# Experts' hidden layer: high and low row halves as one 448-column operand, halves joined by three engines

## The edit

The row tiles have 112 rows instead of 120. The high and the low half of an expert's rows lie side by side in one tile, and a high weight block multiplies both in one matmul of 448 columns; its sums go to columns 0 to 223 (high rows) and 224 to 447 (low rows) of one bank. The low weight block multiplies the high rows (224 columns) into columns 0 to 223. A hidden block thus has eight matmuls. ScalarE copies the second half of the bank to SBUF, then writes the rectified high half; VectorE adds the first half of the bank to the copy; GpSimd rectifies the sum and subtracts the high half, which gives the low half. TensorE's order becomes hidden(f), outward(f-2), with three buffers for the halves. GpSimd does its new work between its gathers and scatters.

```diff
-ROWS = 120
+ROWS = 112
...
-        exh = [sb(f"exh{i}", [P, KD, 2 * P], F32R, region2) for i in range(2)]
-        exl = [sb(f"exl{i}", [P, KD, 2 * P], F32R, region2) for i in range(2)]
+        exm = [sb(f"exm{i}", [P, KD, 2, 2 * P], F32R, region2) for i in range(2)]
+        exh, exl = [[exm[i][:, :, z, :] for i in range(2)] for z in range(2)]
         eh = sb("eh", [P, 4, 2 * P], F32R, region2)
-        ehh, ehl = [[eh[:, 2 * z + i, :] for i in range(2)] for z in range(2)]
         ys = [sb(f"ys{i}", [P, DM], F32, region2) for i in range(2)]
         gy = [sb("gy0", [P, ROW], F32, region2)]
         lg = sb("lg", [P, 2, E], F32, region2)
+        third = sb("third", [P, 2, 2 * P], F32R, region2)
+        crossed = [sb(f"crossed{i}", [P, CAP], F32, region2) for i in range(SLOTS)]
         sb("behind_turned", [P, BEHIND], F32, region2)
         gy.append(sb("gy1", [P, ROW], F32, region2))
         gt = sb("gt", [P, 2 * NB, P], F32, region2)
         rows_of = (gx, gy)
+        ehh, ehl = [[eh[:, 2 * z + i, :] for i in range(2)] + [third[:, z, :]] for z in range(2)]
...
+        def crossed_psum(f):
+
+            return bank[:, H_BANK + f % 2, CAP:2 * CAP]
+
+        def both_halves(par, k):
+
+            return exm[par][:, k, :, :].rearrange("p z (t r) -> p z t r", r=P)[:, :, :, 0:ROWS]
...
+            def low_hidden(x, f, high, low):
+
+                pool.wait_ge(sum_ready, (x - 1) * NF2 + f + 1)
+                if not isinstance(x, int):
+                    nc.gpsimd.tensor_tensor(score[:, 0:1], score[:, 0:1], score[:, 0:1], ALU.subtract)
+                nc.gpsimd.tensor_scalar(crossed[f % SLOTS][:, :], crossed[f % SLOTS][:, :], 0.0, None,
+                                        ALU.max).then_inc(positive, 1)
+                pool.wait_ge(positive, (x - 1) * NF2 + f + 1)
+                nc.gpsimd.tensor_tensor(
+                    slots(low), crossed[f % SLOTS][:, :].rearrange("p (t r) -> p t r", r=ROWS),
+                    slots(high).bitcast(F32), ALU.subtract).then_inc(ehl_ready, 1)
+
+            def low_part(x, first, last):
+                for f in range(first, last):
+                    low_hidden(x, f, ehh[f % SLOTS], ehl[f % SLOTS])
+
+            def low_last(x, first, last):
+                for f in range(first, last):
+                    low_hidden(x, f, last_hidden(f, 0), last_hidden(f, 1))
...
+                gather(3)
+                for x in range(1, E):
+                    part = low_part if x < E - 1 else low_last
+                    part(x, 0, 2)
+                    scatter(x - 1)
+                    part(x, 2, 6)
                     if x < E - 3:
                         gather(x + 3)
-                    scatter(x)
+                    part(x, 6, NF2)
...
             def hidden(x, par, f):
                 pe.wait_ge(ewl_ready, x * NF2 + f + 1)
                 if f >= 2:
-                    pe.wait_ge(ehl_ready, x * NF2 + f - 1)
-                at = 0
-                for w, z in split_terms:
-                    for k in range(KD):
-                        last = mm(hidden_psum(f),
-                                  expert_bufs(par)[w][:, f, k * P:(k + 1) * P], slots((exh, exl)[z][par][:, k, :]),
-                                  start=(at == 0), stop=(at == 3 * KD - 1))
-                        at += 1
+                    pe.wait_ge(sum_ready, (x - 1) * NF2 + f - 1)
+                high, low = expert_bufs(par)
+                for k in range(KD):
+                    mm(bank[:, H_BANK + f % 2, 0:2 * CAP].rearrange("p (z t r) -> p z t r", z=2, r=ROWS),
+                       high[:, f, k * P:(k + 1) * P], both_halves(par, k), start=(k == 0), stop=False,
+                       skip_group_check=True)
+                    last = mm(hidden_psum(f), low[:, f, k * P:(k + 1) * P], slots(exh[par][:, k, :]),
+                              start=False, stop=(k == KD - 1), skip_group_check=True)
                 last.then_inc(eh_psum, 1)
 
             def outward(x, par, f):
                 pe.wait_ge(ehl_ready, x * NF2 + f + 1)
                 for t in range(2):
                     for n, (w, z) in enumerate(split_terms):
-                        last = mm(bank[:, Y_BANK + t, 0:DM], (ehh, ehl)[z][f % 2][:, t * P:(t + 1) * P],
+                        last = mm(bank[:, Y_BANK + t, 0:DM], (ehh, ehl)[z][f % SLOTS][:, t * P:(t + 1) * P],
                                   expert_bufs(par)[w][:, f, KD * P:],
                                   start=(f == 0 and n == 0), stop=(f == NF2 - 1 and n == 2))
                     if f == NF2 - 1:
                         last.then_inc(y_psum, 1)
 
-            def expert(x, par):
+            def expert(x, par, first=False):
                 pe.wait_ge(exl_ready, x * 2 + 2)
                 for f in range(NF2):
                     hidden(x, par, f)
                     if f == 1:
                         pe.wait_ge(y0_ready, x)
                         pe.wait_ge(y1_ready, x)
-                    if f:
-                        outward(x, par, f - 1)
-                outward(x, par, NF2 - 1)
+                    if f >= 2:
+                        outward(x, par, f - 2)
+                    if f == 3 and first:
+                        pe.wait_ge(eh_set, 2)
+                for f in range(NF2 - 2, NF2):
+                    outward(x, par, f)
 
...
             def last_expert(x):
                 pe.wait_ge(exl_ready, x * 2 + 2)
                 for f in range(NF2):
                     hidden(x, 1, f)
                     if f == 1:
                         pe.wait_ge(y0_ready, x)
                         pe.wait_ge(y1_ready, x)
-                    if f:
-                        pe.wait_ge(ehl_ready, x * NF2 + f)
-                        outward_tile(x, f - 1, 0)
+                    if f >= 2:
+                        pe.wait_ge(ehl_ready, x * NF2 + f - 1)
+                        outward_tile(x, f - 2, 0)
                 outward_tile(x, 0, 1)
+                pe.wait_ge(ehl_ready, x * NF2 + NF2 - 1)
+                outward_tile(x, NF2 - 2, 0)
+                outward_tile(x, 1, 1)
                 pe.wait_ge(ehl_ready, x * NF2 + NF2)
                 outward_tile(x, NF2 - 1, 0)
-                for f in range(1, NF2):
+                for f in range(2, NF2):
                     outward_tile(x, f, 1)
...
             def expert(x, par, more, rows_at=5):
                 for f in range(NF2):
                     act.wait_ge(eh_psum, x * NF2 + f + 1)
-                    nc.scalar.activation(slots(ehh[f % 2]), hidden_psum(f),
+                    copy(crossed[f % SLOTS][:, :], crossed_psum(f))
+                    nc.scalar.activation(slots(ehh[f % SLOTS]), hidden_psum(f),
                                          ACT.Relu).then_inc(ehh_ready, 1)
...
+            def add_crossed(x, f):
+                dve.wait_ge(ehh_ready, x * NF2 + f + 1)
+                V.tensor_tensor(crossed[f % SLOTS][:, :], bank[:, H_BANK + f % 2, 0:CAP], crossed[f % SLOTS][:, :],
+                                ALU.add).then_inc(sum_ready, 1)
+
             def expert(x, par, more, late=False):
                 for f in range(NF2):
-                    dve.wait_ge(ehh_ready, x * NF2 + f + 1)
-                    V.scalar_tensor_tensor(out=slots(ehl[f % 2]), in0=hidden_psum(f), scalar=0.0,
-                                           in1=slots(ehh[f % 2]).bitcast(F32), op0=ALU.max,
-                                           op1=ALU.subtract).then_inc(ehl_ready, 1)
+                    add_crossed(x, f)
...
+                V.memset(third[:, :, :].rearrange("p z (t r) -> p (z t) r", r=P)[:, :, ROWS:].bitcast(F32),
+                         0.0).then_inc(eh_set, 1)
```

More of the change, by code:

```diff
@@ L40 @@
 BLOCK = 32
-BEHIND = 2520
+BEHIND = 1336
+SLOTS = 3
 SPARES = 5
@@ L359, in bass_linear_attention_mlp_moe @@
         eh_set = sem("eh_set")
+        sum_ready = sem("sum_ready")
+        positive = sem("positive")
         y_psum = sem("y_psum")
@@ L791, in first_pass @@
                 n = read_passes(pool)
-                for x in range(E - 1):
+                gather(3)
[4 more added lines that the diff above has]
+                    part(x, 2, 6)
                     if x < E - 3:
                         gather(x + 3)
-                    scatter(x)
+                    part(x, 6, NF2)
                 return n
@@ L825, in experts @@
                         gather_next(x, base, par)
+                        low_part(x, 0, NF2)
                         scatter_by_copy(x, par)
@@ L829, in experts @@
                     if par:
+                        low_last(x, 0, NF2)
                         pool.wait_ge(y0_ready, x + 1)
@@ L1307, in _ @@
             pe.wait_ge(eh_set, 1)
-            expert(1, 1)
+            expert(1, 1, True)
             n = read_passes(pe)
```

## What the kernel has to compute

```python
def _moe2_ref(x, w_gate, w1, w2):          # x: 1536 x 512, w1: 8 x 512 x 1024, w2: 8 x 1024 x 512
    logits = x @ w_gate
    expert_idx = np.argmax(logits, axis=1)
    ...
    for e in range(E):
        mask = expert_idx == e
        xe = x[mask]
        h = np.maximum(xe @ w1[e], 0.0)
        ye = h @ w2[e]
        out[mask] = gate_w[mask, None] * ye
```

## Baseline

| | |
|---|---|
| median time | 525.02 us |
| span of the profiled execution | 523.7 us |
| TensorE matmul busy | 513.3 us (98%) |
| VectorE busy | 368.3 us (70%) |
| ScalarE busy | 251.2 us (48%) |
| GpSimd busy | 70.5 us (13%) |

### One profiled run, no edit

One profiled execution on the slowest core, in us unless ns is written; L12 is line 12 of the kernel. 1 busy time (PEld: TensorE's weight loads), 2 busy tenths in 40 slices (PEclk: granted clock), 3 DMA queues, 4 the chain that ended last, 5 costly groups with the idle time before them and its releaser, 6 DMA issues.

```text
span 523.7 us, 8533 instructions
## 1 busy us (share of the span) xinstructions
PE 513.3 (98%) x3199; PEld 437.5 (84%) x3199; DVE 368.3 (70%) x622; ACT 251.2 (48%) x433; POOL 70.5 (13%) x86
## 2 busy tenths in 40 slices
PE   8999999999999999999999999999999999999995
PEld 7998888888888887887888888678989999999994
DVE  7889998795865647954766676566778687786820
ACT  4754464635453424432424544476455555555511
POOL 5852000000000000010000020044131120301001
PEclk9999999999999999999999999999999999999998
DMA  8995134213130304647254556158998989986011
GB/s 281 393 321 216 38 124 161 97 64 122 40 120 22 105 16 141 221 136 255 81 153 138 205 191 250 67 174 252 325 327 277 286 272 289 273 291 201 0 29 36
DMA packets 37095, 91.58 MB, mean 175 GB/s; under 512 B 7494, under 2 KB 17734, under 8 KB 33470
## 3 DMA queue, kind: packets, MB, share of 16 engines
q1 hardware_dynamic: 28062, 77.61, 44.4%
q0 software_dynamic: 3712, 11.30, 7.4%
q10 hardware_dynamic: 5280, 2.13, 1.6%
HBM read 78.58 MB, written 13.34 MB: 176 GB/s over the span
## 4 chain that ended last, share of the span: by engine, by line
PE 94%; DVE 1%; DMA 1%; ACT 1%; issue 1%; SPq 0%; POOLq 0%; POOL 0%
PE bank L1021 18%; PE bank L946 17%; PE bank L1235 14%; PE bank L954 13%; PE bank L1245 12%; PE bank L978 6%; PE bank L1169 2%; PE bank L904 2%; PE bank L866 2%; PE bank L1150 2%; PE bank L877 2%; DMA stages<-attn_in 1%; PE bank L1276 1%; PE bank L893 1%; ACT x L1321 1%
## 5 line engine op out<-in xcount | busy, mean ns | idle before, releaser
L1709 DVE TENSOR_TENSOR ewl<-stages,ewh 128x1024 fp32r<-128x1024 f32 x50 | 60.7, 1222 | 12.8 <-ACT ewh L1321 12.7
L1245 PE MATMUL bank<-ewh,eh 128*128 128x512 f32 x192 | 59.7, 392 | 1.0 <-DVE eh L2221 1.0
L1321 ACT ACTIVATE ewh<-stages 128x1024 fp32r<-128x1024 f32 x50 | 52.1, 1052 | 0.3 <-DMA stages<-expert_w 0.3
L1654 ACT ACTIVATE eh<-bank 128x240 fp32r<-128x240 f32 x48 | 17.9, 372 | 52.8 <-PE bank L1235 52.5
L708 POOL DMA_DIRECT2D stages<-expert_w x8 | 4.6, 576 | 256.7 <-DVE more_hl L1709 182.8
L1245 PE MATMUL bank<-ewl,eh 128*128 128x512 f32 x96 | 37.9, 395 | 0.0
L1245 PEld LDWEIGHTS bank<-ewh,eh 128*128 128x128 f32 x192 | 32.8, 189 | 5.7 <-DVE eh L2221 1.5
L1235 PEld LDWEIGHTS bank<-exh,ewh 128*128 128x128 f32 x224 | 33.1, 188 | 4.2
L1235 PE MATMUL bank<-exl,ewh 128*128 128x240 f32 x224 | 34.6, 277 | 0.0
L946 PE MATMUL bank<-xh,gvh 128*128 128x512 f32 x128 | 34.4, 391 | 0.0
L946 PE MATMUL bank<-xl,gvh 128*128 128x512 f32 x128 | 34.2, 389 | 0.0
(11 more groups left out here) (296 smaller groups left out, 1193.1 us busy)
## 6 DMA issues: line engine op xcount, KB each, us to landing
stages<-expert_w SPq DMA_DIRECT2D x21, 1024.0 KB, 8.8
stages<-mlp_w SPq DMA_DIRECT2D x23, 768.0 KB, 4.5
stages<-attn_in SPq DMA_DIRECT2D x18, 512.0 KB, 7.2
stage<-expert_w SPq DMA_DIRECT2D x7, 1024.0 KB, 9.8
stages<-expert_w POOLq DMA_DIRECT2D x8, 512.0 KB, 5.7
stages<-mlp_w SPq DMA_DIRECT2D x13, 256.0 KB, 4.0
stage<-attn_in SPq DMA_DIRECT2D x6, 512.0 KB, 7.8
held<-c SPq DMA_DIRECT2D x12, 256.0 KB, 2.0
```

Of the source, the lines that this page charges most:

```text
L1245: last = mm(bank[:, Y_BANK + t, 0:DM], (ehh, ehl)[z][f % 2][:, t * P:(t + 1) * P], expert_bufs(par)[w][:, f, KD * P:], start=(f == 0 and n ...
L1321: return nc.scalar.activation(dst, src, ACT.Copy)
L1654: nc.scalar.activation(slots(ehh[f % 2]), hidden_psum(f), ACT.Relu).then_inc(ehh_ready, 1)
L1709: V.tensor_tensor(dst, src, high.bitcast(F32), ALU.subtract).then_inc(inc, 1)
```

## Measured

Change in run time: +6.6%.

The changed kernel takes 560.35 us (median, 557.97 to 562.79) beside 525.08 us for the kernel before: ratio 1.066, 95% interval 1.064 to 1.068. It is 35.3 us slower. Its four executions differ with the granted clock of TensorE: the fastest took 557.97 us at a mean of 0.994, the slowest 562.79 us at 0.984, and the profile is of the slowest.

A forecast was written before the change was run, and what follows sets the result against it. The prediction took TensorE to bound the experts' part: about 6.3 us saved, against waits of 2 us at expert starts and some 4 us at gathers, nearly cancelling. It forecast 523.8 us, range 520 to 528.5.

The forecast's parts named there:

- the length of GpSimd's operations: GpSimd's two new operations per hidden block: estimated at 0.5 us each, from 1.05 us for 512 columns.
- the gain: TensorE's hidden blocks: 1.23 us instead of 1.34 us, 0.11 us saved per block, about 6.3 us over 8 blocks of 7 experts.
- the start of an expert: Third hidden block waits for the first's sum: about 1.5 us against 1.23 us, 0.3 us in each of 7 experts, 2 us.
- covered inside an expert: Hidden sums to low half take about 2.6 us instead of 1 us; the later outward step covers this except at two places.
- at the gather: Block 6 in four experts, ready 7.4 us behind hidden block 5, wanted after 6.6: 0.8 us in three, 2.2 in the first.
- The other side: GpSimd's operations take about 1 us each, blocks 6 and 0 are late in every expert: 529 us; chance of slower 0.27.

## Review

### Why the prediction was wrong

It said 523.8 us (520 to 528.5), about no change; the kernel takes 560.35 us instead of 525.08 us.

**The main cause.** The change makes GpSimd a serial link between the hidden sums and the low half that TensorE waits for, and GpSimd's work is held up by VectorE's low-weight operation, which makes the low half of a block of the next expert's weights. Two steps of the prediction failed on this: the length of GpSimd's operations, and the claim that the later outward step covers them. With the two GpSimd operations left out (and with them the rectifying and subtraction of the low half), everything else of the change kept, and its gathers and scatters no longer between low halves, the kernel takes 520.70 us, below the 525.66 us of the kernel before beside it. So the whole loss, and 4.96 us of gain that it buries, comes through GpSimd. It has three parts, which add up to it within 0.4 us. The largest is the hold-up: 21.7 us go when the low-weight operation takes one of its two operands from PSUM instead of SBUF and so leaves these low weights uncomputed (538.67 us). Another 6.8 us go when four gathers are issued behind the low halves instead of before the last two (553.53 us), and 11.5 us are left with both edits (532.19 against 520.70 us). The first two parts hold the half-clock stretches behind long waits as well: between single executions with the same mean granted clock of 0.994 the two edits gave 19.5 us (557.97 to 538.49 us) and about 3.3 us.

**Mostly right: the gain.** The prediction put a hidden block of four 448- and four 224-column matmuls at 1.23 us instead of 1.34 us, 6.3 us in all. In the trace the block takes 1.24 to 1.25 us, and the kernel without GpSimd's operations is 4.96 us faster than before. About 1.1 us of this is a wait of the kernel before for VectorE that is nearly gone there, which the prediction did not count; without it the gain is 3.9 us.

**Mostly right: the start of an expert.** It expected the third hidden block of an expert to wait 0.3 us for the first sum. Without GpSimd's operations, it starts 0.22 us behind the start of the last matmul of the second block, where 0.10 us is usual: about 0.1 us late.

**The step that failed: the length of GpSimd's operations.** The prediction took 0.5 us for each of the two, half of what an operation of 512 columns took in the attention part. Where VectorE's operation does not hold them up, they take 0.77 us (rectify) and 0.67 us (subtract): 224 of 512 columns, 44%, took 64% of the 1.05 us in the subtraction, and more in the rectifying. In the changed kernel they take 0.98 and 1.02 us in the mean, up to 1.83 us. The two together are 2.0 us instead of 1.0 us, eight times an expert.

**What it did not see: the meeting with VectorE.** An operation of GpSimd that started 0.03 us behind VectorE's low-weight operation (two operands in SBUF, 1.23 us) took 1.83 us; with one of VectorE's operands in PSUM and the same length, 1.22 us, the same operation took 0.80 us, and the means over all blocks fell to 0.77 and 0.67 us. The Trainium skill states the rule in "SBUF — State Buffer", section "SBUF: two separate sides": VectorE and GpSimd share one pair of ports, an exclusive lock, which a VectorE operation with two SBUF inputs contends for with a GpSimd operation that reads SBUF. This trace agrees that the two meet: 1.83 against 0.80 us, and the longer one ended 0.63 us after VectorE's operation, most of its bare length. VectorE makes such an operation in nearly every block, soon after the sum that GpSimd waits for, and the two mostly meet: in an expert without a gather, six of the eight blocks had a GpSimd operation of 1.25 us or more. The trace of the kernel before showed it already, in gathers that TensorE did not wait for (2.09 us at 353.04 us, 2.08 us at 363.67 us); the timeline of VectorE and GpSimd at the first:

```profile
351.66 1.08 POOL L730 DMA_INDIRECT gx<-x_rows,idx  x1 [3.18 <-issue]
351.82 2.36 DVE L1709 TENSOR_TENSOR ewl<-stages,ewh 128x1024 fp32r<-128x1024 f32 x2 [0.37 <-ACT ewh L1321]
353.04 2.09 POOL L730 DMA_INDIRECT gx<-x_rows,idx  x1 [0.30 <-issue]
```

Two transfers of the same kind take 1.08 and 2.09 us; the second starts about when the second of two low-weight operations does. The prediction took the length of a gather as fixed.

**The step that failed: "covered inside an expert".** The prediction let the outward step, which now comes two blocks later, cover the longer way everywhere but at the start of an expert and, in four experts, at the gather. With 2.0 us for a pair, and 2.4 us of scatter in front of block 2, which the sum left out, the cover is short in blocks 0, 1, 2 and 6 of experts 1 to 6, and in block 7 of the two of them without a gather (block 1 is late by 0.3 us, block 2 by 1.4 us): one without a gather takes 26.2 us instead of the 21.82 us of before. In one expert with a gather, the gather ended 7.1 us behind hidden block 5 where the prediction had 5.9 us, and the low half of block 6 was ready after 9.7 us where it had 7.4 us. Behind the gather, TensorE's matmuls stood still for 2.2 to 4.0 us where the prediction had 0.8 to 2.2 us, and behind three of these four waits the granted clock fell to 0.50, once for 6.2 us.

**The other side as it was named.** The prediction named GpSimd operations of about 1 us as the strongest way to a slower kernel. This is what came in the mean, by the hold-up and not by the bare length; but it was priced at 529 us, 4 us above the time before: it counted late blocks 0 and 6 and no further hold-up behind them.

### What to carry to other kernels

Before work goes to GpSimd, look at what VectorE does at that time: operations with two SBUF operands can add most of their length to GpSimd's (here 0.77 us became 1.83 us beside one of 1.23 us), so a chain that runs through both engines is sized with the sum, not with each engine's free time (GpSimd was idle for 87% of the span here). A queue that also issues gathers and scatters in program order puts their whole length in front of whatever follows, and a link in a chain that bounds the kernel is sized by the worst of these. When the bounding engine has no slack, taking the new link out in one run tells at once whether the rest of a change is worth keeping.

### What the runs showed of the hardware

The hold-up is not symmetric here: GpSimd's operation grew from 0.77 to 1.83 us, while VectorE's low-weight operation grew only from 1.22 to 1.25 us in the mean of its main group, and to between 1.38 and 1.49 us where it began during one of GpSimd's. Issuing an indirect transfer is held up in the same way (2.00 us beside VectorE's operation, 1.03 us in the mean once that has an operand in PSUM). And of GpSimd's two operations on 128x224, the one with a single input takes longer (0.77 us) than the one with two (0.67 us).
